# Attention in query blocks of 128 rows, with the decay inside the score product

**Trace summary.** One profiled execution on the slowest core, in us unless ns is written; L12 is line 12 of the kernel. 1 busy time (PEld: TensorE's weight loads), 2 busy tenths in 40 slices (PEclk: granted clock), 3 DMA queues, 4 the chain that ended last, 5 costly groups with the idle time before them and its releaser, 6 DMA issues. The chain is left out here.

```text
span 1033.5 us, 20379 instructions
## 1 busy us (share of the span) xinstructions
PE 960.5 (93%) x5312; PEld 791.9 (77%) x5313; DVE 512.4 (50%) x1183; ACT 435.9 (42%) x1040; POOL 407.4 (39%) x609
## 2 busy tenths in 40 slices
PE   5999999999999338999999999994999999999998
PEld 4676677677677227888888888873999999999996
DVE  4677687778677668834748850000432121212121
ACT  4566677677667603433333333342332221212111
POOL 5576666666667234645546553324010100000000
PEclk8899999899999768999999999996999999999999
DMA  5343634543634248635536651103320100000000
GB/s 135 76 112 80 144 86 108 120 110 84 149 80 132 78 56 248 223 106 162 189 113 209 208 184 41 41 31 104 120 72 21 41 22 12 21 21 11 21 11 31
DMA packets 44241, 98.43 MB, mean 95 GB/s; under 512 B 13992, under 2 KB 17064, under 8 KB 44208
## 3 DMA queue, kind: packets, MB, share of 16 engines
q1 hardware_dynamic: 37168, 80.17, 28.2%
q0 software_dynamic: 3440, 11.27, 3.6%
q10 hardware_dynamic: 3600, 6.56, 1.6%
HBM read 81.90 MB, written 16.08 MB: 95 GB/s over the span
## 5 line engine op out<-in xcount | busy, mean ns | idle before, releaser
L668 PE MATMUL psO<-pT,v_sb 96*64 96x288 f32 (+2 forms) x576 | 129.5, 372 | 0.6 <-ACT pT L570 0.6
L343 POOL TENSOR_SCALAR decay<-cumrow,cumcol 96x96 f32<-96x96 f32 (+2 forms) x192 | 118.9, 619 | 25.0 <-DMA cumrow<-cum_dram 13.4
L540 ACT ACTIVATE prob<-negs,rowmin 96x96 f32<-96x96 f32 (+2 forms) x192 | 109.4, 570 | 38.7 <-DVE rowmin L411 36.9
L1106 POOL TENSOR_TENSOR m_h_low<-hT,m_h_high 128x512 fp32r<-128x512 f32 x50 | 79.2, 1606 | 103.4 <-ACT hT L1154 103.4
L668 PEld LDWEIGHTS psO<-pT,v_sb 96*64 96x64 f32 x576 | 76.6, 142 | 50.3 <-issue 7.9
L411 DVE CUSTOM_DVE_ANT_0 negs<-psS,decay 96x96 f32<-96x96 f32 (+2 forms) x192 | 96.3, 502 | 32.6 <-POOL decay L348 19.4
L651 PE MATMUL psT<-ident,prob 96*96 96x96 f32 x672 | 94.3, 257 | 6.1 <-DVE pT L461 5.4
L762 DVE TENSOR_TENSOR wexp_low<-raw,wexp_high 128x1024 fp32r<-128x1024 f32 x62 | 98.8, 1596 | 2.1
L1456 PE MATMUL o_psU<-x_high,wb_high 128*128 128x384 f32 x288 | 97.5, 339 | 0.0
L1458 PE MATMUL o_psU<-x_high,wb_low 128*128 128x384 f32 x288 | 96.3, 334 | 0.0
L1457 PE MATMUL o_psU<-x_low,wb_high 128*128 128x384 f32 x288 | 96.2, 334 | 0.0
(11 more groups left out here) (166 smaller groups left out, 1969.9 us busy)
## 6 DMA issues: line engine op xcount, KB each, us to landing
raw<-in_w SPq DMA_DIRECT2D x64, 512.0 KB, 4.6
qk_raw<-in_qk SPq DMA_DIRECT2D x64, 288.0 KB, 4.5
cumrow<-cum_dram SPq DMA_DIRECT2D x32, 216.0 KB, 4.1
ys_dram<-y ACTq DMA_DIRECT2D x25, 256.0 KB, 2.0
v_sb<-in_v SPq DMA_DIRECT2D x32, 144.0 KB, 2.1
x_dram<-xall SPq DMA_DIRECT2D x4, 1152.0 KB, 6.8
raw<-in_wf SPq DMA_DIRECT2D x6, 768.0 KB, 4.5
out_rows_dram<-out_rows SPq DMA_DIRECT2D x18, 256.0 KB, 2.0
```

What stands on the lines that cost most here:

```text
L343: nc.gpsimd.tensor_scalar(decay[:, slot, 0:n], cumrow[:, p, 0:n], 1.0, cumcol[:, p, u:u + 1], ALU.mult, ALU.add).then_inc(decay_raw, 1)
L540: nc.scalar.activation(prob[:, u % 3, 0:n], negs[:, u % 3, 0:n], ACT.Exp, bias=rowmin[:, u % 3:u % 3 + 1], scale=-1.0, accum_out=rowsum[:, ...
L668: last = nc.tensor.matmul(psO[0:D, at:CW], v_sb[:, p, j, :], pT[c][:, j, at:CW], start=(j == 0), stop=(j == nj - 1))
L1106: nc.gpsimd.tensor_tensor(hl[:, half, :], hT[:, half, :], hh[:, half, :].bitcast(F32), ALU.subtract).then_inc(h_lo, 1)
```

**Old kernel.**

| what | value |
|---|---|
| time, median of 3 | 1031.05 us |
| span of the profiled execution | 1033.5 us |
| TensorE busy, whole span | 960.5 us (93%) |
| VectorE, ScalarE, GpSimd busy, whole span | 512.4, 435.9, 407.4 us |
| 20 to 200 us (attention): TensorE busy, matmuls | 175.57 us, 1130 |
| the same stretch: VectorE, ScalarE, GpSimd busy | 130.99, 117.15, 118.28 us |
| the same stretch: mean granted clock | 0.95 |
| 380 to 393 us (first expert tiles): TensorE busy, DMA share | 9.63 us, 0.84 |

**Computes.**

```python
scores = scale * np.matmul(q, k.transpose(0, 1, 3, 2))
log_f = np.log(np.clip(f, 0.0001, 1.0))
cum = np.cumsum(log_f, axis=-1)
decay = cum[:, :, :, None] - cum[:, :, None, :]
scores = np.where(causal, -1000000000.0, scores + decay)
scores = scores - np.max(scores, axis=-1, keepdims=True)
attn = np.exp(scores)
attn = attn / (np.sum(attn, axis=-1, keepdims=True) + 1e-09)
attn_out = np.matmul(attn, v)
...
logits = xn @ en.T / tau
expert_idx = np.argmax(logits, axis=1)
out[mask] = gate_w[mask, None] * (np.maximum(x[mask] @ w1[e], 0.0) @ w2[e])
...
h = np.maximum(np.maximum(x @ w1, x @ w2), x @ w3)
return h @ w_out
```

**Modification.** A head has five query blocks: one of 64 rows (run as 128) and four of 128, against 128, 192, 320, 448 and 576 keys. The decay is four more contraction rows of the second of two score products (high and low part of the cumulated logarithm, and ones). v has a 65th column of ones, so the value product gives the row sums too. The mask is a constant tile. GpSimd splits q and k (two copies, two subtractions). Division and storing into the token tile happen once a head. x is stored in 20 blocks of 128 rows, and the places and gates of the tokens are rearranged in SBUF by VectorE instead of passing through DRAM. The output rows are written in the new order of the blocks.

```diff
-RB = 96
-CH = 3
-CW = CH * RB
+HALF = P // 2
...
+    d.AUG = 4
+    d.OW = d.D + d.E + 2
...
+        def keys(u):
+
+            return max(P, HALF + u * P)
+
+        def rows_at(u):
+            return max(0, u * P - HALF)
+
+        def score_banks(p, u):
+
+            return (2 * p + u) % 4
+
+        def outputs(p0, width):
+            return psX[:, 0:NB * OW].rearrange("p (u c) -> p u c", c=OW)[:, :, p0:p0 + width]
...
         def load_v(eng, k, p):
-            eng.dma_start(v_sb[:, p, :, :],
-                          d.v[ds(k, 1), :, :].rearrange("a p (n c) -> (a p) n c", c=D)).then_inc(v_loaded[p], 16)
-
-        def load_cumrow(eng, k, p):
-            eng.dma_start(cumrow[:, p, :], d.cum_dram[ds(k, 1), :].to_broadcast([RB, S])).then_inc(cumrow_loaded[p], 16)
+            head = d.v[ds(k, 1), :, :].rearrange("a s c -> (a s) c")
+            eng.dma_start(v_sb[0:HALF, p, 0, 0:D], head[0:HALF, :]).then_inc(v_loaded[p], 16)
+            eng.dma_start(v_sb[:, p, 1:NB, 0:D], head[HALF:S, :].rearrange("(j p) c -> p j c", p=P)
+                          ).then_inc(v_loaded[p], 16)
+
+        def load_aug(eng, k, p):
+            eng.dma_start(two[D:K2, p, :, :].bitcast(F32),
+                          d.aug_dram[ds(k, 1), :, :, :].rearrange("a r t s -> (a r) t s")).then_inc(aug_loaded[p], 16)
...
+                def step(k, p):
+
+                    sp.wait_ge(split_done, (k - 1) * 3)
                     load_qk(sp, k, p)
 
-                def step(k, p, last=False):
-                    if not last:
-                        next_qk(k + 1, 1 - p)
-
-                    sp.wait_ge(decay_ready, k * NB - NB)
-                    load_cumrow(sp, k, p)
-                    sp.wait_ge(pv_done, k * 2 - 2)
+                    sp.wait_ge(scores_done, (k - 1) * NB)
+                    load_aug(sp, k, p)
+
+                    sp.wait_ge(pv_done, (k - 1) * 2)
                     load_v(sp, k, p)
...
+                def split(k, p, count):
 
                     pool.wait_ge(qk_loaded[p], 32 * count)
-                    pool.wait_ge(k_hi_done, k + 1)
-                    nc.gpsimd.tensor_tensor(kl[:, p, :], qk_raw[:, p, 1, :], kh[:, p, :].bitcast(F32),
-                                            ALU.subtract).then_inc(k_ready, 1)
-
-                def head(k, p, count, last=False):
-
                     if not (isinstance(k, int) and k < 2):
-                        pool.wait_ge(decay_ready, NB * (k - 1))
-                    nc.gpsimd.tensor_copy(cumcol[:, p, :], ncum[:, :, ds(k, 1)].rearrange("p n a -> p (n a)")
...
+                        pool.wait_ge(scores_done, NB * (k - 1))
+                    if not (isinstance(k, int) and k == 0):
+                        pool.wait_ge(split_done, 3 * k)
+                    hold(pool, pool_passed)
+                    nc.gpsimd.tensor_copy(one[:, p, :, :], qk_raw[:, p, :, :]).then_inc(high_done, 1)
+                    nc.gpsimd.tensor_copy(two[0:D, p, 1, :], qk_raw[0:D, p, 1, :]).then_inc(split_done, 1)
+                    pool.wait_ge(high_done, k + 1)
+                    nc.gpsimd.tensor_tensor(two[0:D, p, 0, :], qk_raw[0:D, p, 0, :], one[0:D, p, 0, :].bitcast(F32),
+                                            ALU.subtract).then_inc(split_done, 1)
+                    nc.gpsimd.tensor_tensor(one[D:P, p, 1, :], qk_raw[D:P, p, 1, :], one[D:P, p, 1, :].bitcast(F32),
+                                            ALU.subtract).then_inc(split_done, 1)
...
+                def finish(k, p):
+
+                    dve.wait_ge(oT_done, 2 * k + 2)
+                    nc.vector.tensor_scalar(rsum[:, p, :].unsqueeze(2), outputs(D + E, 1), 1e-9, None, ALU.add
+                                            ).then_inc(sums_guarded, 1)
+                    dve.wait_ge(sums_guarded, k + 1)
+                    nc.vector.reciprocal(rsum[:, p, :], rsum[:, p, :]).then_inc(sums_inverted, 1)
+                    dve.wait_ge(sums_inverted, k + 1)
+                    nc.vector.tensor_tensor(d.xall[:, ds((k // HB) * NB, NB), ds((k % HB) * D, D)], outputs(0, D),
+                                            rsum[:, p, :].unsqueeze(2).to_broadcast([P, NB, D]), ALU.mult)
                     nc.vector.tensor_tensor(
-                        d.xall[:, ds((k // d.HB) * NB + CH * c, CH), ds((k % d.HB) * D, D)],
-                        psX[0:RB, 0:CH * (D + E)].rearrange("p (n c) -> p n c", c=D + E)[:, :, 0:D],
...
+                        d.parts[:, ds((k // HB) * NB, NB), ds(k % HB, 1), :].rearrange("p n a e -> p n (a e)"),
+                        outputs(D, E), rsum[:, p, :].unsqueeze(2).to_broadcast([P, NB, E]), ALU.mult
+                    ).then_inc(x_done, 1)
+
+                def head(k, p, first=False, last=False):
+                    row_min(k, p, 2)
+                    row_min(k, p, 3)
+                    take(k, p, 0, first)
+                    row_min(k, p, 4)
+                    if not last:
+                        row_min(k + 1, 1 - p, 0)
+                    if not first:
+                        finish(k - 1, 1 - p)
+                    take(k, p, 2, first)
+                    if not last:
+                        row_min(k + 1, 1 - p, 1)
+                    take(k, p, 4, first)
...
+                def head(k, p, first=False, last=False, squares=None):
+                    exponentials(k, p, 1)
+                    exponentials(k, p, 2)
+                    exponentials(k, p, 3)
+                    if not first:
+                        o_copy(k - 1, 1)
+                    take(k, p, 1, first)
+                    if squares is not None:
+                        square_of(squares)
+                    exponentials(k, p, 4)
+                    if not last:
+                        exponentials(k + 1, 1 - p, 0)
+                    o_copy(k, 0)
+                    take(k, p, 3, first)
...
+                    bank = score_banks(p, u)
+                    cols = slice(rows_at(u), rows_at(u) + P)
+                    width = n if n <= 512 else n // 2
+                    for i in range(n // width):
+                        at = slice(i * width, (i + 1) * width)
+                        o = psS[:, bank + i, 0:width]
+                        nc.tensor.matmul(o, one[:, p, 0, cols], one[:, p, 1, at], start=True, stop=False)
+                        last = nc.tensor.matmul(o, two[:, p, 0, cols], two[:, p, 1, at], start=False, stop=True)
                     last.then_inc(scores_done, 1)
...
+                    w = (QA, QB)[c]
+                    first_row = (0, QA)[c]
+                    blocks = (3, NB)[c]
+                    for j in range(blocks):
+                        at = max(0, j * P - HALF - first_row)
+                        turned = (pTa, pTb)[c]
+                        last = nc.tensor.matmul(psO[0:D + 1, at:w], v_sb[:, p, j, :], turned[:, j, at:w],
+                                                start=(j == 0), stop=(j == blocks - 1))
...
                 def head(k, p, count, first=False, last=False):
                     for u in range(NB):
                         if u + 3 < NB:
-                            scores(k, p, u + 3)
+                            scores(k, p, u + 3, count)
                         elif not last:
-                            scores(k + 1, 1 - p, u + 3 - NB)
-                        if u == 3 and not first:
-                            out_transposes(k - 1, 1)
-                        if u == 5:
-                            out_transposes(k, 0)
+                            scores(k + 1, 1 - p, u + 3 - NB, count + p)
                         transposes(k, p, u, first)
                         if u == 1 and not first:
                             value_product(k - 1, 1 - p, 1, count - (1 - p))
+                        if u == 2 and not first:
+                            out_transposes(k - 1, 1)
                         if u == 3:
                             value_product(k, p, 0, count)
-
+                        if u == 4:
+                            out_transposes(k, 0)
...
+TURNS = ((1, 0, 2), (2, 0, 3), (3, 0, 4), (4, 0, 3), (4, 3, 2))
+TURNS_THROUGH = (1, 1, 2, 3, 5)
...
-                sp.wait_ge(pos_ready, 1)
-                with nc.allow_non_contiguous_dma(reason="one word a token"):
-                    sp.dma_start(d.pos_dram.rearrange("(n p) -> p n", p=RB), pos_u[:, :].bitcast(I32)
-                                 ).then_inc(d.pos_stored, 16)
-                    sp.wait_ge(gate_ready, 1)
-                    sp.dma_start(d.gate_dram.rearrange("(n p) -> p n", p=RB), gate[:, :]).then_inc(d.pos_stored, 16)
...
-                sp.wait_ge(d.pos_stored, 32)
-                with nc.allow_non_contiguous_dma(reason="one word a token"):
-                    sp.dma_start(d.pos[:, :].bitcast(I32), d.pos_dram.rearrange("(t p) -> p t", p=P)
-                                 ).then_inc(token_loaded, 16)
-                    sp.dma_start(d.gate[:, :], d.gate_dram.rearrange("(t p) -> p t", p=P)).then_inc(token_loaded, 16)
```

(211 more changed lines are left out.)

460 lines of the change are left out of this document (172 added, 288 removed).

**Effect.** Slower: a run takes 3.3% more time than it did.

The changed kernel takes 1065.95 us in the median (1064.6 to 1067.43, 4 runs) against 1030.81 us before: a ratio of 1.0328, 95% interval 1.0308 to 1.0349. It is 35 us slower. The profiled execution took 1062.8 us.

The account below looks back on a forecast made before the run. TensorE was taken as the attention's limit, with stalls on the late q and k load after the change. From 1031 us, 10 us (attention) and 6 us (behind it) were subtracted, start-up and output level: 1015 us, range 990 to 1034.

Parts of the forecast that it names:

- The mechanism: In the attention, q and k loads queue behind v's load, GpSimd does the whole split, and TensorE stalls in each head.
- TensorE's work in a head: In the attention, fewer value columns, transposes and output turns leave an estimated 9.0 us of TensorE work a head.
- The chain: Attention, per head: q and k landing 4.5 us, issues some 1.3 us, GpSimd's split about 5.0 us, together near 11 us.
- the clock: TensorE in the attention: clock lost after stalls perhaps lifts the period from 10.0 to 10.2 us a head.
- The first formula: Attention period a head as the mean of chain and TensorE work: (11 + 9)/2 = 10.0 us.
- The stretch behind the attention: Behind the attention, one-word stores and loads go away and routing has 20 blocks, not 24: 6 us saved.
- The start: The start-up of the kernel, claimed to stay level.
- The strongest other side: Attention: v's rows delay the load, copies take twice as long, stalls halve the clock: 10.9 us a head, 1041 us; slower 0.19.

**Why the prediction was wrong.**

Forecast were 1015 us and a gain; measured are 1066 us and a loss of 35 us.

**The main cause of the loss is a load in the wrong place of a queue.** The change moved the load of q and k behind the v load of the head before, which waits for a value product, and it put the whole split of q and k on GpSimd behind the landing. This chain is 12.3 us long where a head has 8.3 us of TensorE work. TensorE stalled in every second head, 70.0 us in all, and its granted clock was at 1.2 GHz for some microseconds behind the stalls (0.50 in the 4.6 us behind one of them). With the load put back ahead of the v load, and nothing else changed, the kernel took 983.5 us, 48 us less than before the change.

The balance of the attention, from rows of the two kernels (20 to 343 us before, 20 to 380 us after, 20 to 298 us with the load put back): outside TensorE's busy time there are 7.1 us before, 73.4 us after, 17.4 us with the load put back. Busy time is 315.9, 286.7 and 260.6 us. The last two are nearly the same matmuls (1660 and 1665 on record) at a granted clock of 0.87 and 0.96. So the change takes 55 us of work from TensorE, adds 66 us of waiting and 26 us of slower clock, and ends 37 us behind.

Step by step:

- **The mechanism was named, and it was right.** The forecast said that the load of q and k would stand behind the v load, that GpSimd's split would follow in one piece, and that TensorE would stall. The trace shows this chain, and the run with the load put back ahead of the v load, 82 us faster, shows that it is the cause.
- **TensorE's work in a head was over-sized**: 9.0 us forecast, 8.3 us measured. The value product alone went from 3.7 us (2.57 and 1.12) to 3.0 us (1.86 and 1.11); scaled by the forecast's columns (1856 for 2016) it would have been 3.4. The 9.98 us that the forecast read as an undisturbed head before is the longer of two kinds that take turns (9.55 and 9.98 us). The error was on the safe side, but a shorter head also leaves less room for the chain.
- **The chain was under-sized**: near 11 us forecast, 12.3 us measured. The split was taken as 5.0 us and measured 4.6 us; the forecast's own terms add up to 4.75, and 1.2 and 0.7 us for the two copies do not follow from the one row named for them (663 ns for 480 elements), only with a second one of the same trace (587 ns for 384). They came out at 1.14 and 0.66 us. What was missing is ahead of it: 2.2 us from the end of the value product to the first issue of the q and k load, and 5.3 us from there to GpSimd's start, against 1.3 and 4.5 us. The two subtractions took 1.39 us each on 576 elements. The Trainium skill, GPSIMD Engine Reference, section "3.1 Elementwise — side-by-side cycle accounting", gives about 2.6 cycles an element at 1.2 GHz for two inputs; my estimate from that page is 1.25 us and the start of the instruction. The trace agrees: 1.39 us leaves 0.14 us for the start.
- **The step that failed is the clock.** The forecast took 10.0 us a head as the mean of chain and work, and 0.2 us for the clock lost behind stalls. The first formula held up: over the ordinary stalls (12.2 + 8.2) / 2 = 10.2 us. But the clock cost 1.2 to 2.6 us behind a stall, 2.0 us on the mean, and so 1.0 us a head, five times the forecast. In one of the dearer cases, behind a stall of 3.77 us, the same work took 7.50 us instead of 5.07 us. This makes 11.2 us a head. The balance above gives the same size by another way: 26 us of slower clock over 32 heads. I had smoothed the stall into 1 us in each head; it comes as one of 3.8 us in every second head. Against the forecast the clock is some 26 us too little, which by itself turns the gain of 16 us into a loss.
- **A term was left out: the store of x in the same queue.** The forecast put it at nothing. It lengthened three of the stalls to near 9 us, and two heads with such a stall took 27.5 us instead of 22.4: 15 us in all. With it the mean would be 11.7 us a head; the heads at the start and the end, which stall less or not at all, bring it to the measured 11.5. Forecast were 10.2, and 1.3 us over 32 heads are 42 us.
- **The stretch behind the attention** was forecast 6 us faster and came out 7.7 us faster in the two executions compared. But this stretch varies: from the last store of x to the end it took 686.3 and 683.7 us in the two traces with the old blocks, and 678.7, 680.5 and 682.0 us in the three with the new ones. The means are 4.6 us apart, so the direction is shown and the size lies near 5 us. The second expert tile no longer waits for its gathered rows: before, TensorE stood idle for 3.00 us there, and after, the turn of these rows at 422.53 us follows without a gap. Which part is due to the one-word transfers that went away was not isolated.
- **The start** was forecast level and is 2.7 us later (16.29 instead of 13.57 us for the same score product). TensorE's first instruction waits there until 14.22 us for VectorE, which makes the decay rows first (6.41 to 11.32 us); no run took this apart further.
- **The strongest other side** was told as 10.9 us a head and 1041 us, from slow v rows, copies that take twice as long, and stalls that halve the clock. The last part came true, and with it the direction: the clock was at half behind the stall. The copies took 1.14 and 0.66 us as forecast. Even so 1041 us was too little by 25 us.

A run with one subtraction left out of GpSimd's split confirms the size. The 16 waits fell from 70.0 to 50.7 us together, the ordinary ones by the 1.4 us that were taken out, the clock rose from 0.87 to 0.91, and the kernel took 1035.6 us. And the same late load in the kernel before the change cost only 21.5 us: there only the three heads behind a store of x stalled. Two things are different there, three engines share the work behind the landing and a head is 10.4 us long; which of them hides the load was not run apart.

Open stays how the 55 us of work that TensorE lost divide among the parts of the change (wider turns, fewer value passes, fewer output turns); no run did one of them alone.

**What to carry to other kernels.**

Here the loads share one issuing engine, and each stood behind the semaphores ahead of it: in one head that was followed, the q and k load went out at 135.30 us, 2.2 us after the value product that the v loads had waited for. Before a load is moved, write down the chain from the event that frees the queue to the first use (issue, landing, preparation) and set it against one period of the loop; the faster the loop, the earlier the load must go. The Trainium skill, DMA: Bandwidth & Descriptors, section "Rules for kernel authors", asks to issue the DMA early and wait on its semaphore late; the run with the load put back shows what that is worth here, 82 us.

A stall cost more than its length on TensorE: here some 3.8 us of waiting brought 1.2 to 2.6 us of slower work behind it, and waits near 2.4 us, in the run with one subtraction left out, still left the mean clock at 0.91. And do not spread a stall evenly over the turns of a loop. In this loop, with two buffers, it gathered in every second turn.

**What the runs showed that I had not expected.**

- Score products of 128 columns cost about as much as those of 288. In the changed kernel the pair with 128 columns starts at 133.10 and 133.24 us, and the turn that follows at 133.36, so 0.14 and 0.12 us; a pair with 288 columns starts at 139.03 and 139.17, and the turn at 139.31, 0.14 us each. The old kernel had padded its narrow blocks to 256 columns; what that cost or gave, no run tried.
- One store of x in SyncE's queue lengthened a stall from 3.8 to 8.78 us, in two equal parts. The store has to wait until the block of x is done, so the q and k load behind it was issued 4.7 us after the value product (105.35 to 110.02) instead of 2.2. And it landed later: GpSimd's start came 7.8 us after the issue (110.02 to 117.83) instead of 5.3.
- The store is also what is left to gain. With the load put back, the three pairs of heads around a store take 23.0 to 23.8 us each, where an undisturbed pair takes 16.3: 21 us, 13.4 us of it in waits for the decay rows and the rest in slower work behind them.
